# Row transposes and logits moved into the last items of the attention, one block for attention, routing and experts

## What was changed

- Attention, routing and experts share one block. `k_norm`, `k_sq`, `maskb` and `x_inv` of the attention now lie in the memory of `we1`, the experts' first weights.
- The expert embedding is transposed and split in items 20 and 21. Tiles 0 and 1 are transposed in item 21, tiles 2 to 10 in the instructions of item 22, and their splits follow in items 21 to 23. Tiles 11 to 23 are left to `route`.
- The logits are made tile by tile: the turned rows (`x_t`) are the stationary operand and the embedding parts (16 columns) move, so the result is in token order, and the turning back falls away.
- Items 22 and 23 no longer compute their state change, which nothing reads.
- The first weight pieces are loaded after item 20 instead of 22 and the first two are split inside the attention; the rows of chunks 0 to 4 go to DRAM once tile 21 is stored.
- The order of the weight pieces in the steps of expert 0 is changed.

```diff
+class RowLogits:
+    RING = 6
+    LAG = 3
+    def banks(self, bank):
+        return [bank[4], bank[5], bank[1], bank[2]], bank[6]
+    def bank_of(self, bank, t):
+        return self.banks(bank)[0][t % 4 if t >= 4 else t % 2]
...
+    def turn(self, pe, bank, t):
+        pe.wait_ge(self.stored, t + 1)
+        if t == 6:
+            pe.wait_ge(self.last_x, NT)
+        elif t == 7:
+            pe.wait_ge(self.last_y, NT)
+        else:
+            pe.wait_ge(self.ready, 2 + max(0, t - (1 if t < 6 else 3)))
+        to = self.bank_of(bank, t)
+        for c in range(DC):
+            last = self.nc.tensor.transpose(to[:, P * c:P * c + P], self.rows[:, t, P * c:P * c + P], self.ident[:])
+        last.then_inc(self.turned, 1)
+    def logits(self, pe, bank, t):
+        pe.wait_ge(self.ready, t + 3)
+        for c in range(DC):
+            for a in range(2):
+                last = self.nc.tensor.matmul(self.banks(bank)[1][:, 2 * E_N * t:2 * E_N * t + 2 * E_N],
+                                             self.x_t[:, t % self.RING, a, c, :],
+                                             self.en_t[:, c].rearrange("p a e -> p (a e)"),
+                                             start=c == a == 0, stop=c == DC - 1 and a == 1)
+        last.then_inc(self.done, 1)
+    def turn_some(self, pe, bank, first, end):
+        for t in range(first, end):
+            self.turn(pe, bank, t)
+            if t >= self.LAG:
+                self.logits(pe, bank, t - self.LAG)
...
+    OUT = NT - 3
...
+        def changes_state(it):
+            return 0 <= it.n < NT - 2
...
-            sp.wait_ge(s_o, NT - 1)
+            sp.wait_ge(s_o, OUT)
             for j in range(NSLOT):
                 weights.load(sp, 0, j)
...
+                if it.n == OUT + 1:
+                    logits.turn_some(pe, bank, 2, 4)
...
-                if n0.exists():
+                if changes_state(n0):
                     freed(pe, s_w1, n0)
                     state_change(n0)
...
-                    freed(pe, s_st, n1.after(-1))
+                    freed(pe, *((s_st, n1.after(-1)) if changes_state(n0) else (s_w1, n0)))
                     keys_by_state(n1)
...
+                if it.n == OUT + 1:
+                    logits.turn_some(pe, bank, 6, 8)
                 if n1.exists():
                     freed(pe, s_rc, n1)
                     correction(n1)
...
+                if it.n == OUT + 1:
+                    logits.turn_some(pe, bank, 8, EARLY)
...
+                if it.n == OUT + 2:
+                    for t in range(5, 8):
+                        logits.high(act, bank, t)
+                    weights.high(act, 0, 1)
+                    for t in range(8, EARLY):
+                        logits.high(act, bank, t)
...
+                if it.n == OUT + 1:
+                    logits.low(dve, bank, 2)
+                    logits.low(dve, bank, 3)
+                    weights.low(dve, 0, 0)
-                if n0.exists():
+                if changes_state(n0):
                     new_state(n0)
...
+EARLY = 11
...
+            sp.wait_ge(logits.stored, NT - 2)
+            for c in range(NCH - 1):
+                keep_rows(c)
+            weights.load(sp, 0, NSLOT)
+            keep_rows(NCH - 1)
...
-            for t in range(2 * GT):
-                turn_tile(t)
-            for gr in range(GROUPS):
-                logits(gr)
-                if gr + 2 < GROUPS:
-                    for t in range(GT * (gr + 2), GT * (gr + 3)):
-                        turn_tile(t)
...
+            logits.turn_some(pe, bank, EARLY, NT)
+            for t in range(NT - logits.LAG, NT):
+                logits.logits(pe, bank, t)
...
+            for t in range(EARLY, NT):
+                logits.low(dve, bank, t)
+                if t == 15:
+                    dve.wait_ge(logits.squared, NT)
+                    link(nc.vector.tensor_scalar(nrm[:, 0], ss[:], TINY, None, ALU.max))
+                if t == 17:
+                    weights.low(dve, 0, 2)
+                if t == 21:
+                    dve.wait_ge(s_act, 1)
+                    root_to_reciprocal(nrm[:, 0], nrm[:, 1], nrm[:, 2], nrm[:, 3], nrm[:, 4])
+            dve.wait_ge(logits.done, NT)
             dve.wait_ge(s_pool, 1)
...
+            link(nc.vector.tensor_reduce(work[:, 0], halves.rearrange("p t a e -> p t e a"), axis=AX.X, op=ALU.add))
```

More of the change, by code:

```diff
@@ L64, in ends_keys, with attention @@
     return B <= it.n < NT and it.b == B - 1
-def attention(nc, pers, kq_rows, k_tok_in, k_pad_in, v_tok_in, beta_in, weights, expert_emb, tau):
+def attention(nc, block, pers, kq_rows, k_tok_in, k_pad_in, v_tok_in, beta_in, weights, logits, expert_emb, tau):
     xrows = pers["xrows"]
@@ L90, in sem @@
             return ctx.enter_context(nc.semaphore(name))
+        early = weights.we1[:].rearrange("p a b c f -> p (a b c f)").bitcast(F32)
+        k_norm = early[:, 0:1536].rearrange("p (b h d) -> p b h d", b=B, h=H)
+        k_sq = early[:, 1536:1920].rearrange("p (h d) -> p h d", h=H)
+        maskb = early[:, 1920:3968].rearrange("p (a h b i) -> p a h b i", a=2, h=H, b=2)
+        x_inv = early[:, 3968:6016].bitcast(F16).rearrange("p (b h i) -> p b h i", b=B, h=H)
         ident16 = sb("ident16", [P, P], F16)
@@ L127, in attention @@
         squares = sb("squares", [P, 2, DM])
+        logits.place(sb)
         bank = [ctx.enter_context(nc.psum_tensor(f"bankA{i}", [P, 512], F32)) for i in range(8)]
+        pers["bank"] = bank
         m_bank, x_bank, y_bank, hop_bank = bank[0:4]
@@ L160, in attention @@
         s_xp = [sem(f"x_in_psum{i}") for i in range(LV - 1)]
-        s_x = [sem(f"x_ready{i}") for i in range(LV - 1)]
+        s_x = [sem(f"x_ready{i}") for i in range(LV - 2)] + [logits.last_x]
         s_yp = [sem(f"y_in_psum{i}") for i in range(LV)]
-        s_yv = [sem(f"y_ready{i}") for i in range(LV)]
+        s_yv = [sem(f"y_ready{i}") for i in range(LV - 1)] + [logits.last_y]
         s_ksp = sem("ks_in_psum")
@@ L175, in attention @@
         s_qs = sem("qs_in_psum")
-        s_op = sem("out_in_psum")
-        s_o = sem("out_stored")
+        s_op, s_o = logits.last_out, logits.stored
         s_dsp = sem("ds_in_psum")
@@ L182, in attention @@
         s_ed = sem("emb_steps_by_vector")
-        s_sq = sem("rows_squared")
-        block = ctx.enter_context(nc.Block(no_gpsimd_drain=True))
+        s_sq = logits.squared
+        def changes_state(it):
+            return 0 <= it.n < NT - 2
         def rows(f):
@@ L239, in body @@
                     load_kq(rows_of)
-                if it.n >= 0 and nxt.exists():
+                if it.n >= 0 and changes_state(nxt):
                     sp.wait_ge(s_dsp, it.n + 1)
@@ L521, in body @@
                     queries_by_state(n1)
+                if it.n == OUT + 1:
+                    logits.turn_some(pe, bank, 4, 5)
                 if n2.exists():
@@ L529, in body @@
                     first_solution(n1)
+                if it.n == OUT:
+                    logits.turn_some(pe, bank, 0, 1)
+                if it.n == OUT + 1:
+                    logits.turn_some(pe, bank, 5, 6)
                 if n3.exists():
@@ L543, in body @@
                     gram(n5)
+                if it.n == OUT:
+                    logits.turn_some(pe, bank, 1, 2)
+                if it.n == OUT + 1:
+                    logits.turn_some(pe, bank, 6, 8)
                 if n1.exists():
@@ L546, in body @@
                     correction(n1)
+                if it.n == OUT - 1:
+                    pe.wait_ge(s_ea, 3)
+                    pe.wait_ge(s_bp, 2 * NT)
+                    pe.wait_ge(s_x2, NT)
+                    logits.turn_embedding(pe, bank)
+                if it.n == OUT + 1:
+                    logits.turn_some(pe, bank, 8, EARLY)
                 if n3.exists():
@@ L610, in body @@
                     keep_solution(n0)
+                if it.n == OUT + 1:
+                    logits.high(act, bank, 1)
+                if it.n == OUT + 2:
[4 more added lines that the diff above has]
+                        logits.high(act, bank, t)
                 if n3.exists():
@@ L616, in body @@
                     keep_y(n1, 3)
+                if it.n == OUT + 1:
+                    logits.high(act, bank, 2)
+                    logits.high(act, bank, 3)
                 if n2.exists():
@@ L629, in body @@
                     embedding(it.n - 15)
+                if it.n == OUT + 1:
+                    weights.high(act, 0, 0)
                 if n0.after(-1).exists():
@@ L638, in body @@
                     half_residual(n1)
+                if it.n == OUT:
+                    logits.high(act, bank, 0)
+                if it.n == OUT + 1:
+                    logits.high(act, bank, 4)
             for n in range(B):
@@ L751, in body @@
                     solution(n0)
+                if it.n == OUT + 2:
+                    for t in range(6, EARLY):
+                        logits.low(dve, bank, t)
```

(108 more changed lines are left out.)

112 lines of the change are left out of this document (41 added, 71 removed).

## The program it belongs to

```python
# B, H, S, D = 4, 8, 768, 48; N = 3072 tokens, DM = 384, E = 8 experts, F = 1024, dense 2048
def _attn_ref(q, k, v, beta):            # per batch and head, over the tokens t
    k_n = k / (norm(k) + 1e-6)
    y[t] = q[t] @ state
    state += beta[t] * outer(k_n[t], v[t] - k_n[t] @ state)
def _moe_ref(x, expert_emb, tau, w1, w2):
    logits = xn @ en.T / tau             # xn, en: rows over their norms
    idx = argmax(logits); gate = softmax(logits)[idx]
    out[idx == e] = gate * (relu(x @ w1[e]) @ w2[e])
def _moe2_ref(x, w_in, w_out):
    return elu(x @ w_in) @ w_out
```

## Baseline

| | before |
|---|---|
| median of 3 runs | 982.1 us |
| the profiled execution's time | 982.09 us |
| its span | 980.1 us |
| TensorE matmuls busy | 885.4 us (90%) |
| VectorE busy | 574.3 us (59%) |
| ScalarE busy | 566.4 us (58%) |
| GpSimd busy | 237.4 us (24%) |
| mean granted TensorE clock | 0.974 |

### Its profile

How to read it: one execution, slowest core, us unless ns; L and a number is a source line. 1 busy time by engine, 2 the same in 40 slices (tenths; PEclk the granted TensorE clock), 3 DMA queues, 4 the chain that set the end, 5 groups by cost and what they waited for, 6 DMA issues and landing times. The chain is left out here.

```text
span 980.1 us, 27574 instructions
## 1 busy us (share of the span) xinstructions
PE 885.4 (90%) x11569; PEld 605.6 (62%) x11569; DVE 574.3 (59%) x997; ACT 566.4 (58%) x1065; POOL 237.4 (24%) x292
## 2 busy tenths in 40 slices
PE   3799998998987548999999999999999999999997
PEld 2687887877875235666666766555555555555554
DVE  7677777877755859656655533444444444444443
ACT  3677877877864437666666534445454454544543
POOL 5476666765551064000000000001010010010101
PEclk9899999999997859999999999999999999999999
DMA  8144433333105555555544400000000000000000
GB/s 318 48 127 119 139 112 111 111 96 99 46 4 174 171 151 181 147 147 146 144 147 148 130 1 2 1 1 33 1 17 17 1 32 0 0 32 0 33 1 33
DMA packets 38301, 78.79 MB, mean 80 GB/s; under 512 B 4008, under 2 KB 26672, under 8 KB 38192
## 3 DMA queue, kind: packets, MB, share of 16 engines
q1 hardware_dynamic: 35120, 67.76, 22.7%
q0 software_dynamic: 3072, 9.44, 2.9%
HBM read 67.74 MB, written 9.44 MB: 79 GB/s over the span
## 5 line engine op out<-in xcount | busy, mean ns | idle before, releaser
L1633 PE MATMUL bankH<-rows_or_y,wd 128*128 128x512 f16 (+1 forms) x864 | 201.6, 379 | 1.6 <-PEq L1784 1.6
L1645 PE MATMUL bankO<-wd,gd_hi 128*128 128x384 f16 x768 | 187.4, 326 | 1.3 <-DVE gd_lo L1722 0.7
L1633 PEld LDWEIGHTS bankH<-rows_or_y,wd 128*128 128x128 f16 x864 | 84.5, 98 | 93.6 <-issue 1.7
L1645 PE MATMUL bankO<-wd,gd_lo 128*128 128x384 f16 x384 | 125.2, 326 | 0.0
L695 DVE CAST_PREDICATED merge<-pair_mask,bankA 128x512 f16<-128x512 uint16 x120 | 85.2, 710 | 48.0 <-PE bankA L394 47.5
L1645 PEld LDWEIGHTS bankO<-wd,gd_hi 128*128 128x128 f16 x768 | 74.6, 98 | 62.7 <-DVE gd_lo L1722 3.5
L1749 POOL DMA_INDIRECT out<-o_rows,dest x24 | 25.6, 1068 | 343.2 <-ACT o_rows L1699 337.7
L1715 DVE SCALAR_TENSOR_TENSOR gd<-hd_exp,hd 128x512 f32<-128x512 f32 x96 | 66.4, 692 | 66.8 <-ACT hd_exp L1685 66.8
L1722 DVE SCALAR_TENSOR_TENSOR gd_lo<-gd,gd_hi 128x512 f16<-128x512 f32 x96 | 66.5, 692 | 64.4 <-ACT gd_hi L1693 64.4
L1392 PE MATMUL bankM<-xs_t,we 128*128 (+1 forms) x576 | 95.7, 315 | 8.9 <-DVE xs_t L1528 4.9
L1693 ACT ACTIVATE gd_hi<-gd 128x512 f16<-128x512 f32 x96 | 60.4, 629 | 69.0 <-DVE gd L1715 69.0
(11 more groups left out here) (218 smaller groups left out, 1586.7 us busy)
## 6 DMA issues: line engine op xcount, KB each, us to landing
kq_t<-in_kq_rows SPq DMA_DIRECT2D x24, 512.0 KB, 4.8
stage<-in_moe_w SPq DMA_DIRECT2D x24, 512.0 KB, 3.7
stage<-in_moe_w SPq DMA_DIRECT2D x32, 384.0 KB, 3.7
k_tok<-in_k_pad SPq DMA_DIRECT2D x24, 384.0 KB, 3.5
k_norm<-in_k_tok SPq DMA_DIRECT2D x24, 192.0 KB, 2.5
v_in<-in_v_tok SPq DMA_DIRECT2D x24, 192.0 KB, 2.6
x_rows<-rows_or_y SPq DMA_DIRECT2D x24, 192.0 KB, 3.6
stage<-in_moe_w_in SPq DMA_DIRECT2D x8, 384.0 KB, 3.2
```

The costliest lines, as they stand in the source:

```text
L1633: last = nc.tensor.matmul(h_bank[f % 4][:, :], wd1[:, a, c, P * f:P * f + P], y_t[:, b, c, bass.ds(blk * NB, NB)], start=c == a == b == 0, ...
L1645: last = nc.tensor.matmul(o_bank[s][:, 0:DM], (g_lo if a else g_hi)[:, f % 4, P * s:P * s + P], wd2[:, b, f, :], start=f == a == b == 0, s ...
```

## Measured

The kernel now needs 1.6% less time.

The kernel after takes 967.08 us (median of 4 runs, 966.17 to 967.46) against 982.36 us before (4 runs, 980.97 to 985.64). The ratio of the means is 0.9838, with a 95% interval of 0.9813 to 0.9864: the kernel is faster, by 15.3 us of the median. The profiled execution took 967.46 us, its span is 965.3 us.

The account below looks back on a forecast made before the run. The stretch from the last tile's store to the experts overlaps nothing, so it is paid in full. Savings of 14.1, 1.5 and 0.5 us (16.1) less 1 us: 982.1 - 15.1 = 967.0 us, between 962.5 and 971.5 us.

Parts of the forecast that it names:

- The serial stretch from the last store to the scaled logits: After the attention's last tile store: 12.1 us instead of 26.2, a saving of 14.1 us, with VectorE pacing 13 tiles.
- VectorE's part: In that stretch: 6.8 us for 13 tiles at 0.52 us each, 1.2 us for one weight piece, 1.5 us for norms.
- The pipeline filled: In the stretch after the last store: 1 us estimated to fill the pipeline.
- the end took: Close of the stretch before the scaled logits: 1.6 us estimated for the last products and the one reduction.
- Against it I set 1 us, for TensorE at the low clock: Late tiles: 1 us loss, since transposes and products per tile can exceed VectorE's 0.52 us until the clock rises.
- The last items, forecast 2.0 us shorter: Items 22 and 23 of the attention: dropped state changes save 1.5 us and 0.5 us before the last store.
- the state change of item 23: Last attention item: dropping it brings the last tile's store forward by 1.5 us.
- 0.5 us net for item 22: Last item but one: dropping its state change saves 0.5 us; splits and a weight piece take most of the gain.
- The rival, that early tiles hold up the chain by some 9 us and late weight pieces stall expert 0 by 9 us: Items 21 to 23 and expert 0: both delays eat the whole gain, 985 us; chance of slower 0.03.
- the later weight pieces and the new order of expert 0's steps: Expert 0: counted as zero cost, because they have slack behind the gathers.

## Afterwards

### Why the prediction was right, and what its sum hid

**The main cause.** The kernel is faster because the stretch between the attention's last items and the token order holds less serial work. From the residual of item 22, the last but one, to the scaled logits it takes 29.87 us after, against 46.47 and 46.84 us in two traces before: 16.8 us less, where the medians differ by 15.3 us. Variants split the 16.8 us in steps. In them all 24 tiles are transposed and split after the last item, and in one TensorE also makes five idle float32 transposes per tile, whose results nobody uses, at the places of the eleven early tiles:

| step | from | to | us |
|---|---|---|---|
| products by tile, no turning back, no border, no state change in the last two items | 46.66 (mean of two) | 41.60 | 5.1 |
| four weight pieces taken from between the tiles | 41.60 | 41.18 | 0.4 |
| TensorE kept at its full clock by work in the waits | 41.18 | 36.37 | 4.8 |
| eleven tiles finished before the last item's store | 36.37 | 29.87 | 6.5 |

The two last steps, 11.3 us, are the early tiles against these variants. With all 24 tiles done late and all else as in the kernel after, the kernel took 979.0 us instead of 967.1; with the idle transposes added, 974.3 us. Of the 11.3 us, 2.4 us are costs that only such variants have: 1.5 us at the first four late tiles, which share two banks, and 0.9 us of a GpSimd product in the last item, which runs while VectorE splits a weight piece (1.75 us instead of 0.83 us). That leaves some 9 us, an estimate, still more than half of the 16.8 us. The 5.1 us and the 0.4 us are rough for the same reason: these costs, and the moment at which the clock rose, enter there too.

**The serial stretch from the last store to the scaled logits, forecast as 26.2 us turning into 12.1 us: right.** It measured 11.32 us. VectorE's part, from 309.21 to 319.01 us, was 9.8 us, where 6.8 + 1.2 + 1.5 = 9.5 us were forecast for 13 tiles, a weight piece and the norms. The pipeline filled in 0.5 us instead of 1, since the first of these tiles was turned before the last store, and the end took 1.0 us instead of 1.6.

**"Against it I set 1 us, for TensorE at the low clock": wrong, in sign.** This was to cover tiles that take TensorE longer than VectorE's 0.52 us until the clock rises. The working holds where the clock is low: with all tiles late a tile took 0.88 us there. What failed is that the clock of the kernel before in that stretch (0.58 of full speed) was carried over to the kernel after. The moved transposes are TensorE work, and the place they moved to was where its waits had let the clock fall: after the change the granted clock is 1.00 from 290 to 315 us, a tile costs TensorE 0.52 us, and nothing was lost. With all tiles late the clock was 0.50, its low level, from 300 to 320 us. So the early tiles paid a second time, 4.8 us by the variant with idle transposes, and the forecast named no such gain. The Trainium skill says on its page "TensorE: Matmul & The Clock Gate", Part 1, that "the default state is throttled, and activity releases the throttle"; the idle transposes, which do nothing but be active, agree.

**The last items, forecast 2.0 us shorter: nearly right, by parts that were not.** They measured 1.7 us (20.27 to 18.55 us). The forecast had 1.5 us for the state change of item 23, read off its 32 products at the low clock (1.53 us), and 0.5 us net for item 22. With both state changes put back into the kernel after, item 23 took 0.9 us longer, for these products now took 0.96 us at the full clock, and item 22 took 2.2 us longer. But what was put into item 22 ate all of its gain: it took 10.46 us before and 10.74 us after, and 9.46 us with idle transposes in place of the early tiles. Item 23 got 2.0 us shorter (9.81 to 7.81 us), 0.9 us by its state change and most of the rest by the clock: its last 32 products took 1.14 us instead of 1.95 us.

**The rival, that early tiles hold up the chain by some 9 us and late weight pieces stall expert 0 by 9 us (985 us): did not come.** The early work cost the chain of the last two items some 1.6 us, against the variant with idle transposes at the same clock. Expert 0's output came 48.06 us after the token order, within the 46.88 to 50.92 us of two traces before. So the later weight pieces and the new order of expert 0's steps, counted as zero, show no cost beyond what the kernel before does by itself.

**The total agreed more closely than its parts.** 967.1 us against a forecast of 967.0 us is luck to that tenth. The last items and the serial stretch together gained 16.6 us, where 15.1 us net were forecast; the attention up to item 22 was 4.5 us longer and expert 0 2.9 us shorter in the first pair of traces, neither of them forecast. Two traces of the kernel before differ by 3.0 and 4.0 us in these two parts, which covers the second and most of the first.

**Open.** Whether the shared block and the moved buffers slow the attention a little. Item 22's residual came at 285.6 and 288.7 us in the two traces of before, and at 286.5 to 291.0 us (mean 289.7) in six traces with the new layout. The means differ by 2.6 us, the spreads are 3.0 and 4.5 us. The old buffers alone in the new kernel were not tried, and the first and second trace of before may be from different chips.

### What to carry to other kernels

Work for an engine that is idle in the waits of a serial chain is worth moving there even where another engine paces the stretch it leaves: count what it takes off that stretch, and, if it is TensorE's, what a full clock gives the chain itself. Read the granted clock where the work lands and not where it came from. When a variant puts work back, look for costs of its own before its loss is booked as the gain: here 2.4 of 11.3 us were such. And before two parts of a trace are explained that the change doesn't touch, take a second trace of the kernel before: here such parts moved by 3 to 4 us between traces of one kernel, while the stretch at issue repeated to 0.4 us.

### What the runs showed of the hardware

Taking TensorE's work out of the waits kept its clock low into the next stretch. With the state changes dropped and the tiles late, the granted clock stayed at 0.50 from 300 to 320 us, until 9.9 us after the last store. In the first trace of before it is 0.58 from 300 to 310 and 0.91 from 310 to 320 us. Five idle transposes at each of eleven places held it at 1.00 up to 320 us, and the tiles came every 0.52 us instead of 0.88 us. TensorE was busy 5.96 us of the window from 300 to 310 us without them and 7.87 us with them.

GpSimd and VectorE took longer in two places where they worked at the same time. GpSimd's product `u` (128x384, float32) took 1.75 and 1.74 us in the two variants where VectorE split a weight piece, with both inputs in SBUF, at the same time, and 0.83 us in the kernel after and in the variant where no piece was there. TensorE's products behind it began 1.8 us after the start of `u` in the two variants, and 0.9 us after it in the variant without the piece.

The other way round, VectorE's gating of rows in expert 0 takes longer where GpSimd zeroes the pad. In the first trace of before:

```profile
377.10 3.39 DVE L1523 TENSOR_SCALAR rows_or_y<-rows_or_y,gate 128x384 f32<-128x384 f32 x2
...
378.07 2.20 POOL L1361 MEMSET xs_t<- 128x2496 f16 x1
```

and in the kernel after:

```profile
366.73 2.20 POOL L1441 MEMSET xs_t<- 128x2496 f16 x1
...
367.68 1.79 DVE L1594 TENSOR_SCALAR rows_or_y<-rows_or_y,gate 128x384 f32<-128x384 f32 x2
```

Two such operations take 0.8 us elsewhere (median 0.41 us each); here they end 0.2 and 0.5 us after the memset does, the longest at 3.05 and 1.47 us. All six further traces show the same pair, with 1.8 to 1.9 us. The page "GPSIMD Engine Reference" of the Trainium skill, section "Specifications", says that GpSimd shares its SBUF interfaces with VectorE, with contention for VectorE instructions in a two-port mode or with two SBUF inputs. The traces agree in that the two collide; that the interface is the reason was not tested, and which mode the gating ran in no trace shows. The pair took 3.39 us in the first trace of before and 1.89 us in the second, which is up to 1.5 us of the 4.0 us by which the two differ in expert 0.
